# Second MLP's first product from seven block products instead of eight, its 2,048 units in two rounds

**Profile.** One profiled execution on the slowest core, in us unless ns is written; L12 is line 12 of the kernel. 1 busy time (PEld: TensorE's weight loads), 2 busy tenths in 40 slices (PEclk: granted clock), 3 DMA queues, 4 the chain that ended last, 5 costly groups with the idle time before them and its releaser, 6 DMA issues.

```text
span 1552.5 us, 21557 instructions
## 1 busy us (share of the span) xinstructions
PE 1517.0 (98%) x8896; PEld 1370.2 (88%) x8896; DVE 570.5 (37%) x764; ACT 512.1 (33%) x800; POOL 12.1 (1%) x11
## 2 busy tenths in 40 slices
PE   5799999999999999999999999999999999999999
PEld 4699999999999999999988888888888888888887
DVE  3762534425253442513443333333332333333322
ACT  4542524334252433411433222222222222223222
POOL 1100000000000000000000000000000000000000
PEclk8899999999999999999999999999999999999999
DMA  8611303021130300010510101010100101010000
GB/s 237 155 46 45 79 17 83 23 76 46 43 79 15 84 23 30 0 58 1 208 68 1 55 0 54 1 54 0 34 20 0 54 0 54 0 55 0 28 1 27
DMA packets 115610, 71.92 MB, mean 46 GB/s; under 512 B 83056, under 2 KB 97392, under 8 KB 115568
## 3 DMA queue, kind: packets, MB, share of 16 engines
q1 hardware_dynamic: 115568, 71.32, 15.6%
HBM read 52.43 MB, written 18.87 MB: 46 GB/s over the span
## 4 chain that ended last, share of the span: by engine, by line
PE 95%; DVE 2%; ACT 1%; issue 0%; SPq 0%; DMA 0%; DVEq 0%; ACTq 0%
PE pair L395 65%; PE pair L527 8%; PE pair L528 8%; PE pair L526 8%; PE pair L416 2%; PE pair L420 1%; PE pair L433 1%; PE pair L417 1%; ACT qT_hi L567 1%; DVE qT_lo L716 1%; DVE kv_lo L715 0%; SPq L281 0%; ACT kv_hi L564 0%; DMA q_in_sb<-in_q_dram 0%; DVE w_lo L751 0%
## 5 line engine op out<-in xcount | busy, mean ns | idle before, releaser
L395 PE MATMUL pair<-x_hi,w_hi 128*128 128x288 f32 x1152 | 247.8, 297 | 3.7 <-DVE second L726 3.7
L395 PE MATMUL pair<-x_lo,w_hi 128*128 128x288 f32 x1152 | 247.0, 296 | 0.0
L395 PE MATMUL pair<-x_hi,w_lo 128*128 128x288 f32 x1152 | 246.9, 296 | 0.0
L395 PE MATMUL pair<-y_lo,win_hi 128*128 128x512 f32 x576 | 224.1, 389 | 0.0
L395 PE MATMUL pair<-y_hi,win_hi 128*128 128x512 f32 x576 | 224.1, 389 | 0.0
L395 PE MATMUL pair<-y_hi,win_lo 128*128 128x512 f32 x576 | 224.1, 389 | 0.0
L526 PE MATMUL pair<-wo_hi,g_hi 128*128 128x512 f32 x576 | 224.1, 389 | 0.0
L527 PE MATMUL pair<-wo_lo,g_hi 128*128 128x512 f32 x576 | 224.1, 389 | 0.0
L528 PE MATMUL pair<-wo_hi,g_lo 128*128 128x512 f32 x576 | 224.1, 389 | 0.0
L855 DVE SCALAR_TENSOR_TENSOR g_lo<-t_sb,columns,g_hi 128x512 fp32r<-128x512 f32 x144 | 108.2, 752 | 289.9 <-ACT g_hi L689 289.1
L689 ACT ACTIVATE g_hi<-t_sb,columns 128x512 fp32r<-128x512 f32 x144 | 104.5, 725 | 295.4 <-PE pair L528 284.1
(11 more groups left out here) (87 smaller groups left out, 1414.6 us busy)
## 6 DMA issues: line engine op xcount, KB each, us to landing
q_in_sb<-in_q_dram SPq DMA_DIRECT2D x64, 144.0 KB, 3.1
y_scratch<-y_sb SPq DMA_DIRECT2D x32, 288.0 KB, 2.1
y_raw<-y_scratch SPq DMA_DIRECT2D x9, 1024.0 KB, 7.2
v_main<-in_v_dram SPq DMA_DIRECT2D x32, 256.0 KB, 2.7
k_main<-in_k_dram SPq DMA_DIRECT2D x64, 128.0 KB, 2.8
out_dram<-out_sb SPq DMA_DIRECT2D x8, 1024.0 KB, 5.0
win_raw<-in_moe_w_in_dram SPq DMA_DIRECT2D x4, 1024.0 KB, 8.5
w_raw<-in_moe_w_dram SPq DMA_DIRECT2D x6, 512.0 KB, 7.5
```

The costliest lines, as they stand in the source:

```text
L395: mm = nc.tensor.matmul(o, w, tile, start=start and n == 0, stop=stop and n == 2)
```

**Starting point.**

| | before |
|---|---|
| median of three runs | 1555.42 us |
| span of the profiled execution | 1552.5 us |
| TensorE busy, in the whole span | 1517.0 us (98%) |
| VectorE busy | 570.5 us (37%) |
| ScalarE busy | 512.1 us (33%) |
| GpSimd busy | 12.1 us (1%) |
| HBM read, written | 52.43 MB, 18.87 MB |
| share of the chain that ended last | 95% TensorE, 2% VectorE, 1% ScalarE |

**Task.**

```python
kv = np.einsum('bhsd,bhse->bhde', k, v)
out = np.einsum('bhsd,bhde->bhse', q, kv)
rms = np.sqrt(np.mean(out * out, axis=-1, keepdims=True) + 1e-06)
x = out / rms * g_norm                       # then [4608, 512]
h = np.maximum(np.maximum(x @ w1, x @ w2), x @ w3)   # FF1 = 768
x = h @ w_out                                # called y in the kernel
# second MLP
h = x @ w_in                                 # [4608, 512] @ [512, 2048]
r = np.maximum(h, 0.0)
g = s * (r * r) + b
return g @ w_out                             # [4608, 2048] @ [2048, 512]
```

**Modification.** The hidden product of a weight block and a token block is cut in two along each of its three dimensions. Instead of eight products of the quarters, seven are made of sums and differences of quarters (Winograd's form of Strassen's scheme: S1 to S4 are sums of weight quarters, T1 to T4 of quarters of y). Their results are added up in PSUM, by matmuls that accumulate on a bank already copied out, and by VectorE. A token block is now 384 wide and an iteration takes two of them, 768 tokens. The matmuls of the first product have 384 columns, those of the second still 512.

The seven forms of the weights take more room than the four quarters, so the 2,048 hidden units are done in two rounds of 1,024. The first round goes through all six blocks of tokens and stores its outputs in `part_dram`; the second loads new weights, goes through all tokens again, and VectorE adds the stored part to each finished tile. An iteration first makes all 16 hidden blocks (four steps of seven products), then the six output tiles in three PSUM banks. The sums and splits of the next iteration's y are made in single buffers, after this iteration's last product has read them and during the output matmuls. GpSimd splits the second product's weights.

```diff
...
+    W = 384
+    CT = 2 * W
+    NCH = TOK // CT
+    HALVES = 2
+    ITS = HALVES * NCH
+    NP = FF2 // (2 * P * HALVES)
+    SLOTS = 2 * NP
+    KH = DT // 2
+    TT = CT // P
+    ACCS = 3
+    A11, A12, A22, S1, S2, S3, S4 = range(7)
+    B11, B21, B22, T1, T3, T2, T4 = range(7)
+    PRODUCTS = {1: (A11, B11), 2: (A12, B21), 3: (S4, B22), 4: (A22, T4), 5: (S1, T1), 6: (S2, T2), 7: (S3, T3)}
+    BLOCKS = [(1, 1, 0)]
+    for _i in range(1, NP):
+        BLOCKS += [(2, 2, _i - 1), (1, 1, _i), (2, 1, _i - 1), (1, 2, _i - 1)]
+    BLOCKS += [(2, 2, NP - 1), (2, 1, NP - 1), (1, 2, NP - 1)]
+    PLACE = {block: n for n, block in enumerate(BLOCKS)}
+    NB = len(BLOCKS)
...
+    part_dram = nc.dram_tensor("part_scratch", [TOK, DM], F32, kind="Internal").ap()
...
+        x_ps = [pair[2][:, i, 0:W] for i in range(2)]
+        y_ps = [pair[3][:, i, 0:W] for i in range(2)]
+        z_ps = pair[0][:, 0, 0:W]
+        acc_ps = [pair[0][:, 1, :], pair[1][:, 0, :], pair[1][:, 1, :]]
...
+            with eng.Fori(1, NCH - 1) as it:
+                body(it, 0)
+            body(NCH - 1, 0, swap=True)
+            body(NCH, 1)
+            with eng.Fori(NCH + 1, ITS - 1) as it:
+                body(it, 1)
+            body(ITS - 1, 1, last=True)
...
+            def load_win(half, i):
+                first, second_ = ((2 * half + n) * NP + i for n in range(2))
+                n1, n2 = slice(first * P, (first + 1) * P), slice(second_ * P, (second_ + 1) * P)
+                sp.dma_start(win_sum[:, i, A11:A12 + 1, :, :], win_v[:, :, n1]).then_inc(win_in[i], 16)
+                sp.dma_start(win_sum[:, i, S1, :, :], win_v[:, 0:KH, n2]).then_inc(win_in[i], 16)
+                sp.dma_start(win_sum[:, i, A22, :, :], win_v[:, KH:DT, n2]).then_inc(win_in[i], 16)
+            def load_wo2(half, i):
+                for row in range(2):
+                    sp.dma_start(wo2_raw[:, 2 * i + row, :],
+                                 wo2_v[:, (2 * half + row) * NP + i, :]).then_inc(wo2_in[i], 16)
...
+                if swap:
+                    sp.wait_ge(m3_done, NP * (it + 1))
+                    for i in range(NP):
+                        load_win(1, i)
+                for tt in range(TT):
+                    slot = tt % ACCS
+                    rows = bass.ds(c * CT + tt * P, P)
+                    if half == 0:
+                        sp.wait_ge(part_copied, TT * it + tt + 1)
+                        sp.dma_start(part_dram[rows, :], out_sb[slot][:, :]).then_inc(part_stored[slot], 16)
+                    else:
+                        sp.wait_ge(out_ready, TT * c + tt + 1)
+                        sp.dma_start(out[rows, :], out_sb[slot][:, :]).then_inc(out_stored[slot], 16)
+                        if not (last and tt >= TT - ACCS):
+                            sp.wait_ge(out_stored[slot], 16 * (2 * c + tt // ACCS + 1))
+                            load_part(slot, bass.ds(c * CT + (tt + ACCS) * P, P))
+                if swap:
+                    sp.wait_ge(acc_done, TT * (it + 1))
+                    for i in range(NP):
+                        load_wo2(1, i)
+                    for slot in range(ACCS):
+                        sp.wait_ge(part_stored[slot], 32 * NCH)
+                        load_part(slot, slice(slot * P, (slot + 1) * P))
...
+                    pool.wait_ge(wo2_in[i], 32 * (half + 1))
+                    nc.gpsimd.tensor_copy(hi, raw).then_inc(wo2_hi_ready, 1)
+                    pool.wait_ge(wo2_hi_ready, n + 1)
+                    nc.gpsimd.tensor_tensor(lo, raw, hi.bitcast(F32), ALU.subtract).then_inc(wo2_ready, 1)
...
+            def product(bank, p, i, start, stop):
+                w, m = PRODUCTS[p]
+                for kt in range(KH):
+                    terms = ((win_hi, y_hi), (win_hi, y_lo), (win_lo, y_hi))
+                    for n, (wt, mt) in enumerate(terms):
+                        mm = nc.tensor.matmul(bank, wt[:, i, w, kt, :], mt[:, m, kt, :],
+                                              start=start and kt == 0 and n == 0,
+                                              stop=stop and kt == KH - 1 and n == 2, skip_group_check=True)
+                return mm
+            def product_1(it, i, half, swap_in=False):
+                n = NP * it + i
+                first = isinstance(it, int) and it == 0
+                if swap_in or first:
+                    pe.wait_ge(win_ready, NP * half + i + 1)
+                if i == 0:
+                    pe.wait_ge(y_ready, 4 * (it + 1))
+                if not (first and i < 2):
+                    pe.wait_ge(r_ready, NB * it + PLACE[(2, 1, i - 2)] + 1 if i >= 2 else
+                               NB * (it - 1) + PLACE[(2, 1, NP + i - 2)] + 1)
+                product(x_ps[i % 2], 1, i, True, True).then_inc(m1_done, 1)
+            def product_2(it, i):
+                n = NP * it + i
+                if not (isinstance(it, int) and it == 0 and i == 0):
+                    pe.wait_ge(c11_ready, n)
+                product(z_ps, 2, i, True, True).then_inc(m2_done, 1)
+            def product_6(it, i):
+                pe.wait_ge(s1_copied, NP * it + i + 1)
+                product(x_ps[i % 2], 6, i, False, True).then_inc(m6_done, 1)
+            def product_5(it, i):
+                n = NP * it + i
+                if not (isinstance(it, int) and it == 0 and i < 2):
+                    pe.wait_ge(c12_ready, n - 1)
+                product(y_ps[i % 2], 5, i, True, True).then_inc(m5_done, 1)
+            def product_7(it, i):
+                pe.wait_ge(u2_copied, NP * it + i + 1)
+                product(x_ps[i % 2], 7, i, False, True).then_inc(m7_done, 1)
+            def products_4_3(it, i):
+                n = NP * it + i
+                pe.wait_ge(u3_copied, n + 1)
+                product(x_ps[i % 2], 4, i, False, True).then_inc(m4_done, 1)
+                pe.wait_ge(c22_ready, n + 1)
+                product(y_ps[i % 2], 3, i, False, True).then_inc(m3_done, 1)
...
+            def out_part(it, half, tt, slots, wo2_half=None):
+                bank = acc_ps[tt % ACCS]
+                tok = 1 if tt < ACCS else 2
+                toks = slice(tt * P, (tt + 1) * P)
+                m = TT * it + tt
+                for s in slots:
...
+                    pe.wait_ge(g_ready, NB * it + PLACE[(s % 2 + 1, tok, s // 2)] + 1)
+                    if wo2_half is not None and s % 2 == 0:
+                        pe.wait_ge(wo2_ready, NP * wo2_half + s // 2 + 1)
+                    a_hi, a_lo = g_hi[:, s, toks], g_lo[:, s, toks]
+                    nc.tensor.matmul(bank, a_hi, wo2_hi[:, s, :], start=(s == 0), stop=False, skip_group_check=True)
+                    nc.tensor.matmul(bank, a_hi, wo2_lo[:, s, :], start=False, stop=False, skip_group_check=True)
+                    mm = nc.tensor.matmul(bank, a_lo, wo2_hi[:, s, :], start=False, stop=(s == SLOTS - 1),
+                                          skip_group_check=True)
+                    if s == SLOTS - 1:
                         mm.then_inc(acc_done, 1)
...
+            def iteration(it, half, swap=False, last=False):
+                fresh = isinstance(it, int) and it in (0, NCH)
+                new = half if fresh else None
+                for i in range(NP):
+                    product_6(it, i)
+                    if i > 0:
+                        products_4_3(it, i - 1)
+                    product_5(it, i)
+                    if i < NP - 1:
+                        product_1(it, i + 1, half, swap_in=fresh)
+                    product_7(it, i)
+                    if i < NP - 1:
+                        product_2(it, i + 1)
+                out_part(it, half, 0, range(0, 4), new)
+                products_4_3(it, NP - 1)
+                out_part(it, half, 1, range(0, 6), new)
+                out_part(it, half, 0, range(4, SLOTS), new)
+                out_part(it, half, 1, range(6, SLOTS), new)
+                for tt in range(2, TT):
+                    if tt == TT - 1 and not last:
+                        product_1(it + 1, 0, 1 if swap else half, swap_in=swap)
+                        product_2(it + 1, 0)
+                    out_part(it, half, tt, range(SLOTS), new)
+            pe.wait_ge(y_copied, DT * B - 1)
+            product_1(0, 0, 0)
+            product_2(0, 0)
+            pe.wait_ge(y_copied, DT * B)
+            iterations(pe, iteration)
...
+            def copy_s1(it, i):
+                act.wait_ge(m1_done, NP * it + i + 1)
+                if not (isinstance(it, int) and it == 0 and i < 2):
+                    act.wait_ge(c11_ready, NP * it + i - 1)
+                nc.scalar.activation(s1_sb[i % 2][:, :], x_ps[i % 2], ACT.Copy).then_inc(s1_copied, 1)
...
+                for i in range(1, NP):
+                    rectify(it, (2, 2, i - 1))
+                    copy_u2(it, i)
+                    rectify(it, (1, 1, i))
+                    rectify(it, (2, 1, i - 1))
+                    round_g(it, (2, 2, i - 1))
```

(114 more changed lines are left out.)

**Effect.** Change in run time: -1.7%.

The changed kernel takes 1529.86 us (median of four runs, 1527.47 to 1529.95) against 1555.41 us: the ratio is 0.9832, 95% interval 0.9818 to 0.9846. It is faster by 25.5 us, where 40 had been forecast, and lies above the range of 1511 to 1526 us. The gain is clear of the noise but under 2%, the line between "faster" and "the same", so that it counts as the same; the forecast gave that a chance of 0.02.

The account below looks back on a forecast made before the run. The prediction took the second MLP to be bound by TensorE alone: 1555.4 - 42 (fewer, smaller matmuls) + 2 (bubbles) = 1515.5 us, with 1511 to 1526 us in 8 cases of 10.

Parts of the forecast that it names:

- TensorE's saving: First product of the second MLP: 1,728 matmuls (392 us) become 2,016 of 384 columns (350 us), saving about 42 us.
- 2 us of bubbles: Allowance of 2 us added to the time for TensorE bubbles at iteration ends and at the two weight loads.
- VectorE's room in a steady step: One step of seven products: VectorE's passes take 6.6 us against TensorE's 7.3 us, about 90% busy, no stall.
- The feared other side: Chains through two engines run 0.9 us over in each of 48 steps: TensorE waits 44 us, about 1559 us; slower 0.04.
- The room of about 1 us on each chain: Steady step: chains between dependent products hide behind two others, 2.1 us, with about 1 us to spare.
- The starts of the rounds: Mid-kernel weights' swap was to fit under output matmuls, with 2 us allowed for iteration ends and both weight loads.

**Why the prediction was right about the direction and wrong about the time.**

**The main cause of the outcome.** The change takes about 40 us off TensorE and loses 14 of them again, because it gives the split of the second product's weights to GpSimd, at the start of each round, when TensorE depends on VectorE. GpSimd's copies and subtractions read SBUF and hold up VectorE's instructions with two SBUF inputs, and TensorE then waits for their results. The changed kernel takes 1529.86 us against 1555.41. With GpSimd's copies and subtractions replaced by fills that read nothing it took 1515.63 us, and with the same split done by ScalarE and VectorE, nothing left out, 1516.09 us.

**TensorE's saving: right.** The forecast expected one matmul of 384 columns every 0.174 us; they start every 10.05/58 = 0.173 us. Seven products instead of eight were to save 42 us of TensorE, less 2 us of bubbles. The two kernels without GpSimd's reads are 1555.82 - 1515.63 = 40.2 us and 39.7 us below the kernel before. A steady iteration takes 61.96 us, and TensorE is busy for 310.00 us of 310.00 over five iterations.

**VectorE's room in a steady step: no wait, as forecast, but the load was put too high.** The forecast put VectorE's passes at 0.61 and 0.56 us, and their sum at 90% of a step of seven products. Without GpSimd's reads the passes take 0.615 and 0.557 us. But a pass starts before the one ahead of it has ended (two of 0.61 us in a row take 1.14 us), and VectorE is busy for 5.90 of 7.28 us, 81%. The feared other side, 0.9 us of wait in each of 48 steps, did not come. The room of about 1 us on each chain was not measured by itself.

**The starts of the rounds: wrong.** This is the step that failed: the forecast said that what is added is on VectorE and ScalarE, and that the weights' swap fits under the output matmuls, with 2 us for both weight loads and the bubbles. That held for the first product's weights, whose swap cost TensorE no pause. But the forecast left GpSimd out, though the diff gives it eight copies and eight subtractions of 1,024 elements for the second product's weights, and lets the second round's loads of them begin only behind the last output tile (`acc_done`), so that they cannot lie under output matmuls. GpSimd's instructions run at 760 to 779 us, when VectorE sums and splits the last of the first round's weights and begins the first step, and at 1152 to 1168 us, in the first steps of the second round. VectorE's sum of 256 elements then takes 2.51 us instead of 0.42, and a `square` (a pass that multiplies a hidden block by itself) 2.71 us instead of 0.62. The two starts cost 14 us on top of the 2 that were allowed.

**How the 14 us add up.** From the starts of TensorE's matmuls, against the spacing of 0.173 us, the first start loses 2.6, 0.4 and 2.1 us in pauses and the second 1.4 and 4.1 us. Behind the last pause of each start the matmuls come more slowly, most of them 0.32 us apart: twelve spacings take 3.75 us instead of 2.08, and nine take 3.16 us instead of 1.56, which is another 1.7 and 1.6 us. The granted clock in these two stretches (the column after GpSimd's) is 0.53 and 0.50, the lower of the two levels, 1.2 GHz:

```profile
780.60:783.90 3.30, 3.30 (x11) 3.30 (x12) 2.35 (x5) 2.52 (x6) 0.00 (x0) 0.53 0.00 0
1167.00:1169.60 2.60, 2.60 (x8) 2.30 (x9) 2.60 (x4) 0.72 (x2) 0.95 (x1) 0.50 0.00 0
```

The first matmuls behind the three other pauses add some 0.3 us in all, and the sum is about 14.2 us. The difference between the changed kernel and the one with fills is 14.2 us too; as the two were measured at different times, and the kernel before moved by 0.4 us between them, an agreement this close is partly luck.

**Why it is GpSimd's reading, and where it costs.** GpSimd's fills of the same tiles left VectorE's passes alone: a sum under a fill took 0.42 us and a `square` 0.62 us. Five more pairs of GpSimd copy and subtraction on a spare tile, in a steady iteration without weight loads, cost 7.5 us when they ran during the seven products (1537.31 us; 6.7 us in the trace of that iteration), and nothing when they ran during the output matmuls of the same iteration (1528.83 us). So neither the 2 MB loads nor the start of a round as such is to blame. The Trainium skill, in "SBUF — State Buffer", section "Who interferes with whom", says that a VectorE instruction with two SBUF inputs contends with a GpSimd instruction that reads SBUF, not with one that only writes it. The same page of the Trainium skill, section "SBUF: two separate sides", says that whichever of the two starts first has the shared ports for its whole length and blocks the other. The traces agree: a sum that started 0.2 us behind a GpSimd subtraction ended 0.3 us after it (765.09 us against 764.80 us), `square` and the other sums were stretched likewise, and the adds with one input in PSUM kept 0.55 us throughout.

What stays open is how much of each pause goes back to which held instruction; the runs show their sum.

**What to carry to other kernels.**

Work moved to GpSimd is not free because GpSimd is idle: list which VectorE instructions with two SBUF inputs run beside it, and give each the length of the GpSimd instruction that it may meet. Put such work where VectorE has nothing urgent, or leave it with ScalarE and VectorE if a step has room, which gave the fastest complete kernel here (1516.09 us). A pipeline in which VectorE is busy for 81% of a step ran without a wait in the steady state, but what runs beside its first steps must be priced by itself.

**What the runs showed of the hardware.**

- GpSimd and VectorE hold each other: GpSimd's subtraction of 1,024 elements took 2.44 us at 762.36 us and 4.05 us at 769.78 us, where it overlapped VectorE's weight splits, while two of these splits, of 1,792 elements each, took 6.98 us together instead of 4.04.
- A GpSimd fill of 1,024 elements (0.95 us) did not lengthen a VectorE instruction with two SBUF inputs (0.42 us).
- Of the five pauses of TensorE at the two starts (0.4 to 4.1 us), the last of each start (2.1 and 4.1 us) was followed by about 3 us at half the granted clock, which added 1.7 and 1.6 of the 14 us. The longest of the others, 2.6 us, was not: the granted clock behind it, from 772 to 776 us, was 1.00.
